# Attention and two gated feed-forward layers: output blocks in pairs and triples, and another route for the inverse rms

### Which function is being tuned?

```python
def _attn_ref(q, k, v, tau):                 # (4, 8, 576, 64)
    scores = scale * np.matmul(q, k.transpose(0, 1, 3, 2))
    thresh = np.max(scores, axis=-1, keepdims=True) - tau
    scores = np.where(scores >= thresh, scores, -1000000000.0)
    scores = scores - np.max(scores, axis=-1, keepdims=True)
    attn = np.exp(scores)
    attn = attn / (np.sum(attn, axis=-1, keepdims=True) + 1e-09)
    return np.matmul(attn, v).astype(np.float32)

def _moe_ref(x, w_gate, w_val, w_out, rms_g):  # 2304 tokens, 512 -> 1536 -> 512
    rms = np.sqrt(np.mean(x * x, axis=-1, keepdims=True) + 1e-06)
    xn = x / rms * rms_g
    g = xn @ w_gate
    silu = g * (1.0 / (1.0 + np.exp(-g)))
    val = xn @ w_val
    return (silu * val @ w_out).astype(np.float32)

# _moe2_ref: the same without the rms norm. reference: _moe2_ref(_moe_ref(heads joined of _attn_ref))
```

### Which lines change?

The lists of places put the output blocks in pairs in layer one and in triples in layer two. The inverse rms is stored and read back by ScalarE's DMA queue and no longer by SyncE's. The scaling of the next chunk's input moves: two of its eight pieces are at the end of unit 3, and the other six are spread over unit 4.

```diff
-PLACES = ({"first": (0, 0, 1, 1, 2, 3, 5, 6), "middle": (2, 3, 5, 6, 8, 9, 11, 12),
-           "last": (3, 5, 8, 9, 10, 11, 13, 13)},
-          {"first": (-1, -1, -1, -1, -1, -1, 2, 3, 4, 5, 6, 7), "middle": tuple(range(2, 14)),
-           "last": (3, 5, 7, 8, 9, 10, 11, 12, 12, 13, 13, 13)})
+PLACES = ({"first": (0, 0, 1, 1, 5, 5, 9, 9), "middle": (3, 3, 6, 6, 9, 9, 12, 12),
+           "last": (3, 3, 6, 6, 10, 10, 13, 13)},
+          {"first": (-1, -1, -1, -1, -1, -1, 4, 4, 4, 9, 9, 9), "middle": (3, 3, 3, 6, 6, 6, 9, 9, 9, 12, 12, 12),
+           "last": (3, 3, 3, 6, 6, 6, 10, 10, 10, 13, 13, 13)})
...
 # SyncE
-            def spread_rstd(K):
-                sp.wait_ge(s_rstd, K + 1)
-                with nc.allow_non_contiguous_dma("768 tokens, once a chunk"):
-                    sp.dma_start(r1.rearrange("t p -> p t"), rstd[:, :]).then_inc(s_r1, 16)
-                sp.wait_ge(s_r1, 16 * K)
-                sp.dma_start(rstd_all, r1.rearrange("t p -> (t p)").partition_broadcast(P)).then_inc(s_rstd_all, 16)
...
-                if u == 3 and K < CHUNKS - 1:
-                    spread_rstd(K + 1)
                 weights_ahead(2 * U + 2)
...
 # ScalarE
+            def store_rstd(K):
+                act.wait_ge(s_rstd, K + 1)
+                with nc.allow_non_contiguous_dma("768 tokens, once a chunk"):
+                    act.dma_start(r1.rearrange("t p -> p t"), rstd[:, :]).then_inc(s_r1, 16)
+
+            def spread_rstd(K):
+                act.wait_ge(s_r1, 16 * K)
+                act.dma_start(rstd_all, r1.rearrange("t p -> (t p)").partition_broadcast(P)).then_inc(s_rstd_all, 16)
...
+                scaled = u == 3 and K < CHUNKS - 1
...
                 silu_rest(U, 2)
+                if scaled:
+                    store_rstd(K + 1)
                 out_rows_hi(U, 1)
...
                 hidden_hi(U, 0)
+                if scaled:
+                    spread_rstd(K + 1)
...
 # VectorE: normalise_next(K + 1, e, k) scales piece (e, k)
 # before: (0, 0..3) in the second half of unit 3, (1, 0..3) in the first half of unit 4
-                if u == 3 and norm:
-                    normalise_next(K + 1, 0, 0)
                 hidden_first(U)
-                if u == 3 and norm:
-                    normalise_next(K + 1, 0, 1)
+                if u == 4 and norm:
+                    normalise_next(K + 1, 1, 2)
                 sum_three(U, 1)
+                if u == 4 and norm:
+                    normalise_next(K + 1, 1, 3)
...
                 hidden_rest(U, 3)
+                if u == 3 and norm:
+                    normalise_next(K + 1, 0, 0)
+                    normalise_next(K + 1, 0, 1)
# and in the first half of unit 4: (0, 2), (0, 3), (1, 0), (1, 1) where (1, 0) to (1, 3) stood
```

More of the change, by code:

```diff
@@ L1360, in unit @@
                 if u == 4 and norm:
-                    normalise_next(K + 1, 1, 0)
+                    normalise_next(K + 1, 0, 2)
                 if diffs:
@@ L1370, in unit @@
                 if u == 4 and norm:
-                    normalise_next(K + 1, 1, 1)
+                    normalise_next(K + 1, 0, 3)
                 if diffs:
@@ L1380, in unit @@
                 if u == 4 and norm:
-                    normalise_next(K + 1, 1, 2)
+                    normalise_next(K + 1, 1, 0)
                 if diffs:
@@ L1391, in unit @@
                 if u == 4 and norm:
-                    normalise_next(K + 1, 1, 3)
+                    normalise_next(K + 1, 1, 1)
                 if diffs:
@@ L1429, in unit @@
                     input_lo(K + 1, 0)
-                if u == 3 and norm:
-                    normalise_next(K + 1, 0, 2)
                 quadrant(U, 1, 2)
@@ L1438, in unit @@
                     input_lo(K + 1, 1)
-                if u == 3 and norm:
-                    normalise_next(K + 1, 0, 3)
                 quadrant(U, 1, 3)
```

### What does the profiler show before the change?

The page is one execution under the profiler, slowest core; times in us unless marked ns, Lnnn a source line. Parts: engine busy times, 40 slices in busy tenths (PEclk is TensorE's granted clock), DMA queues, the critical chain, the costliest instruction groups (busy, mean ns, idle before and its releaser), DMA issues.

```text
span 1222.1 us, 18966 instructions
## 1 busy us (share of the span) xinstructions
PE 1148.4 (94%) x6584; PEld 997.9 (82%) x6584; DVE 786.3 (64%) x1663; ACT 555.9 (45%) x1023; POOL 245.6 (20%) x297
## 2 busy tenths in 40 slices
PE   4899999997869989999999999999999999999997
PEld 3666666665558978999999999889989999899996
DVE  5788788786767767654575446777866545654542
ACT  4787777776545333442233222454334322432222
POOL 4787787785700000000000000000000000000000
PEclk9999999998989999999999999999999999999999
DMA  6444444443176647562737543397666745555431
GB/s 164 90 115 120 107 116 116 106 116 91 31 258 238 236 178 273 233 247 82 288 138 268 217 171 138 120 344 251 226 246 226 259 153 209 179 194 223 152 131 51
DMA packets 79333, 216.92 MB, mean 177 GB/s; under 512 B 27680, under 2 KB 42016, under 8 KB 70048
## 3 DMA queue, kind: packets, MB, share of 16 engines
q1 hardware_dynamic: 79104, 215.71, 52.0%
q10 hardware_dynamic: 160, 0.30, 0.1%
HBM read 148.93 MB, written 58.20 MB: 169 GB/s over the span
## 4 chain that ended last, share of the span: by engine, by line
PE 79%; DVE 7%; ACT 4%; DMA 4%; issue 3%; POOL 2%; SPq 1%; DVEq 0%; POOLq 0%
PE psum L722 13%; PE psum L723 12%; PE psum L724 12%; PE psum L620 7%; PE psum L641 5%; PE psum L591 4%; PE psum L763 4%; PE psum L764 4%; PE psum L761 4%; PE psum L749 4%; PE psum L748 4%; PE psum L747 4%; ACT probs_t L877 3%; DVE h_raw L1242 1%; DMA r<-rstd 1%
## 5 line engine op out<-in xcount | busy, mean ns | idle before, releaser
L722 PE MATMUL psum<-xs,w_ring 128*128 128x384 f32 x1008 | 346.6, 344 | 23.7 <-DVE three_sum L1242 6.0
L723 PE MATMUL psum<-xs,w_ring 128*128 128x384 f32 x1008 | 343.1, 340 | 0.0
L724 PE MATMUL psum<-xs,w_ring 128*128 128x384 f32 x1008 | 341.7, 339 | 0.0
L722 PEld LDWEIGHTS psum<-xs,w_ring 128*128 128x128 f32 x1008 | 190.4, 189 | 47.8 <-DVE silu L1242 11.7
L723 PEld LDWEIGHTS psum<-xs,w_ring 128*128 128x128 f32 x1008 | 190.5, 189 | 8.2
L724 PEld LDWEIGHTS psum<-xs,w_ring 128*128 128x128 f32 x1008 | 190.6, 189 | 0.0
L983 ACT ACTIVATE h_hi<-h_raw 128x384 fp32r<-128x384 f32 x144 | 75.6, 525 | 249.8 <-DVE h_raw L1273 136.3
L1130 DVE TENSOR_REDUCE neg_max<-psum 128x1 f32<-128x576 f32 x144 | 108.6, 754 | 61.7 <-PE psum L591 61.6
L591 PE MATMUL psum<-k_stack,q_stack 128*128 128x288 f32 (+2 forms) x672 | 128.2, 322 | 17.9 <-DVE q_stack L1117 10.1
L972 ACT ACTIVATE silu<-silu 128x384 f32<-128x384 f32 x108 | 56.5, 523 | 171.6 <-DVE silu L1242 171.6
L620 PE MATMUL psum<-ident,probs 128*128 128x128 f32 x656 | 110.2, 290 | 22.4 <-ACT probs_t L877 20.8
(11 more groups left out here) (91 smaller groups left out, 1681.4 us busy)
## 6 DMA issues: line engine op xcount, KB each, us to landing
w_ring<-w_parts SPq DMA_DIRECT2D x48, 1792.0 KB, 7.4
w_parts<-w_ring SPq DMA_DIRECT2D x24, 1792.0 KB, 6.8
wo_raw<-wo SPq DMA_DIRECT2D x36, 512.0 KB, 7.8
k_raw<-kT SPq DMA_DIRECT2D x30, 288.0 KB, 4.5
q_stack<-q_split SPq DMA_DIRECT2D x60, 144.0 KB, 2.5
w_raw<-wg SPq DMA_DIRECT2D x12, 512.0 KB, 7.9
w_raw<-wv SPq DMA_DIRECT2D x12, 512.0 KB, 8.2
y<-stage SPq DMA_DIRECT2D x3, 1536.0 KB, 7.2
```

Source lines behind the costliest of these rows:

```text
L722: pe.matmul(dst, w_hi, x_hi, start=(fresh and k == 0), stop=False, skip_group_check=True)
L723: pe.matmul(dst, w_hi, x_lo, start=False, stop=False, skip_group_check=True)
L724: mm = pe.matmul(dst, w_lo, x_hi, start=False, stop=(k == 1), skip_group_check=True)
```

### How long did it take before?

| quantity | value |
|---|---|
| median of 3 runs | 1223.79 us (1222.2 to 1224.23) |
| the profiled execution: its time, its span | 1224.25 us, 1222.1 us |
| mean granted TensorE clock | 0.989 |
| PE (TensorE matmul) busy | 1148.4 us, 94% |
| DVE (VectorE) busy | 786.3 us, 64% |
| ACT (ScalarE) busy | 555.9 us, 45% |
| PE in the chain that ended last | 79% of the span |
| idle before the first matmul line of a product (L722) | 23.7 us |

### Faster or slower?

The kernel now needs 0.82% more time.

The changed kernel takes 1233.9 us (median of 4 runs, 1232.2 to 1235.93) against 1223.32 us for the kernel before (4 runs): 1.0082 times as long, 95% interval 1.0069 to 1.0095. It is 10.6 us slower. The profiled execution is the fastest of the four, 1232.2 us with a span of 1229.7 us and a granted clock of 0.982; that of before spans 1222.1 us, so the two profiles are 7.6 us apart and the medians 10.6 us. Both have the same 18966 instructions, and TensorE's matmuls are busy about as long (1146.4 us against 1148.4). What changed is waiting. The lower mean clock is no effect of the change: the first 31 us, ahead of all that was changed, ran at a granted clock of 0.74 in this execution against 1.00 in that of before, which is about the whole difference of the means (0.982 and 0.989).

The account below looks back on a forecast made before the run. The prediction took TensorE as the bound in the two feed-forward layers, with its waits and joints to be won. Its terms, -6 - 5 + 2 - 3 + 7 = -5 us, gave 1218.8 us, range 1210 to 1229.

Parts of the forecast that it names:

- The inverse rms: VectorE's 8.0 us wait for it should vanish, applied at the unit's end with its own queue: about -6 us.
- The last units: In the six last units, blocks at place 6 cover TensorE's load waits for VectorE's silu sums: about -5 us.
- The first units of layer two: Three blocks at place 4 start the sum behind them later: about +2 us.
- Products in a row across the border: Five products without the block after place 2; ten weight-splitting units may each lose up to one block's length: +7 us.
- The joints: Fewer product-behind-block joints, four per unit in layer one, eight in layer two, 0.02 us each: counted -3 us.
- The strongest way to a slower time: VectorE left behind in every unit, 36 losing 0.5 us each: near 1230 us; chance of slower by over 0.2%: 0.24.

### Why the prediction of a faster kernel was wrong

The forecast was 1218.8 us, 5 us faster; the changed kernel took 1233.9 us, 10.6 us slower than before. There are two main causes. Layer two's triples alone cost 8.5 us (1231.76 against 1223.3 us). And the new way of the inverse rms turned a gain into a loss: the later scaling alone, with SyncE's queue kept, took 1215.99 us, 7.7 us faster, but with the store and the read moved to ScalarE's queue as well it took 1228.45 us, 5.2 us slower. Layer one's pairs alone cost 1.4 us. The three parts do not add up (8.5 + 1.4 + 5.2 = 15.1 against 10.6 us). One difference between them is known: the store of the second chunk took 16.4 us with the old places and 11.5 us with the new ones, with the weight load issued at another moment beside it, and unit 4 of that chunk was 30.75 us with the old places and 26.66 us with the new. Whether that is all of it stays open.

**The inverse rms, forecast -6 us, is the step that failed.** The forecast saw that VectorE's wait of 6.5 us and TensorE's stop of 4.6 us in the first chunk would go, and they did: that unit went from 30.41 to 23.81 us. It gave "some" back for ScalarE's wait and put no number to it; that VectorE's wait would vanish was wrong too, since 4.9 us of it stayed, a unit later. In fact the next unit grew from 23.97 to 29.42 us, and the same unit of the second chunk, where there had been no stop at all, from 23.38 to 26.65 us. In the second chunk the values were there 28.1 us behind the start of unit 3 in place of 16.3; the first scaling wanted them at 25.1 (read from the same scaling with SyncE's route). VectorE stood 3.1 us for them and TensorE 3.2 us behind it. Three things were missed.

- The time at which the store is issued. SyncE issued it at 420.5 us, 0.9 us behind the computation; ScalarE reaches it in its program at 427.4 us. In the second chunk it is issued 10.5 us into unit 3 in place of 2.0. That is 8.5 of the 11.8 us by which the values came later there. By itself this would have been hidden: with the same late issue but undisturbed transfers the values were there at 23.8 us, in time.
- The time that the small transfers take beside others. In the second chunk SyncE's own wait had kept its 1792 KB weight loads back until the store had landed and the read was issued: the store took 8.2 us and the read 6.1 us. From ScalarE's queue, with a weight load issued about at the same time, the store took 16.4 us with the old places and 11.5 us in the changed kernel. Holding SyncE until the store had landed brought it to 8.4 us, but the load then ran beside the read, which took 12.0 us; holding it until the read had landed gave 8.2 and 5.1 us, and 1220.35 us in all. A queue of its own gave the transfers no way of their own: GpSimd's queue, otherwise empty, was no better (read 8.7 us, 1228.94 us). The wait that the change was meant to remove looks like a case of the same: in the first chunk SyncE had sent a store of 1792 KB of weights 0.9 us ahead of the small store, which took 14.3 us; with nothing large sent near it, it took 8.3 to 8.4 us there from ScalarE's queue. The Trainium skill says something near this in "DMA: Bandwidth & Descriptors", section "Issuing engines are not separate DMA queues": transfers started by different engines end up on the same 16 DMA engines and interleave. The runs here agree in that another issuing engine did not keep the small transfers apart from the large ones, with the numbers just given.
- That ScalarE stands still, with all that is behind it in its program. It stood 5.3 and 6.0 us. Even with all of the scaling a unit later, so that the values were hardly waited for (1.6 us), the route through ScalarE cost 7.6 us against SyncE's (1224.49 us, +0.8, and 1216.06 us, -6.8), 6.1 us of it in unit 4 of the second chunk: ScalarE stood 9.8 us for a store that took 16.4 us, its h_hi was late, VectorE waited 5.1 us for that, and TensorE 4.2 us. In the first chunk of the same kernel it stood 4.0 us at no cost (unit 4 23.65 us against 23.64). What the 5.3 and 6.0 us of the changed kernel cost by themselves no run shows.

**The last units, forecast -5 us.** They gained 5.3 us as read from their lengths, so the reading of the silu chain was right for them: their loads' wait for silu fell from 7.2 to 1.7 us (the forecast's 11.0 us covered all units). But in layer one it was given back: the three units behind them grew by 3.5 us. With the new lists of the last units alone, 2.7 us came back there and the kernel gained only 2.4 us. TensorE reached the chunk's border earlier, and its first output block then waited 2.4 us in three places for h_lo, the low part of the hidden values. Most of the other 0.8 us is at the first unit of layer two, which does layer one's last output blocks: 25.18 us with the new last units alone, 26.19 us with all new places of layer one. The sum had stopped at the end of the unit that gained.

**The first units of layer two, forecast +2 us.** Chunks 2 and 3 lost 1.67 us each, 3.3 us: right in kind, too small. Placing three blocks behind product 4 delays product 5, so the chain of VectorE's and ScalarE's work behind it starts later; products 3 and 8 now start 0.6 and 1.0 us late.

**Products in a row across the border, forecast +7 us.** This held. In the units that build weights (two of layer one, four of layer two) product 3 started 1.2 to 1.3 us late, behind two_sum (VectorE's sum that empties product 1's bank), and these units are 6.4 us longer in all, because the block that had filled this time was moved behind product 3. The proof is the changed kernel with the first pair or triple of the middle units behind product 2 in place of product 3: 1221.68 us in place of 1233.9 us, with the wait for two_sum at 6.8 us in place of 16.4 us. It helped more than these 6.4 us: these units are 7.4 us shorter than in the changed kernel, and the stops of unit 4, behind the late inverse rms, also shrank by 4.2 us.

**The joints, forecast -3 us.** Each saved joint is worth its 0.02 us: layer one's free middle units are 0.17 us shorter. In layer two, products 7 and 8 now take 1.18 and 1.17 us in place of 1.06, which takes back 0.23 us in each unit, and these units came out 0.04 us longer. Over both layers the measured effect is -0.3 us.

**The strongest way to a slower time** named waits in every unit. It was not that: the units without weight building or border hardly changed (-0.2 to +0.4 us). The loss is in few units, and most of its distance from the forecast is in those that the forecast had counted as gains or had left at their old length.

Put as terms, by unit lengths of the profiles: inverse rms (units 3 and 4 of both chunks, with the places' part in them) +2.0 for -6, last units and the three behind layer one's -1.8 for -5, first units of layer two +3.3 for +2, joints -0.3 for -3, middle units that build weights +6.4 for +7. That is +9.6 us for -5; the inverse rms alone is 8 us of this miss.

### What carries over to other kernels?

A wait in a queue can be useful: it may keep large transfers away from a small one that somebody needs soon. Before moving a small transfer to an idle queue, look at what the old queue will then send in that time, and try moving its consumer later instead, which here was worth 7.7 us by itself. Be wary of a wait for a DMA in the middle of the program of an engine that feeds the bound engine (a stand of 4.0 us cost nothing here, one of 9.8 us cost 6.1), and look where that engine's instruction stands, not only at when its data are ready.

In this kernel with two PSUM banks in turn, where the filler work stood mattered more (12 us for one product's shift) than how it was grouped (0.02 us a joint): put it just ahead of the product whose bank is emptied late. And when a unit gets shorter, read the next one too, since what it waits for may not have become ready sooner.

The parts that gain can be kept together: SyncE's route, the scaling a unit later, the new places in the last units and pairs behind product 2 in layer one took 1212.33 us, 0.96% less than the kernel before (interval 0.81% to 1.1%).

### What did the runs show of the hardware?

- In the second chunk a store of 3 KB as 768 elements took 8.2 to 8.6 us where no weight load was issued within 3 us of it (SyncE's, ScalarE's and GpSimd's queue), 11.1 and 11.5 us with a load of 1792 KB issued 0.8 us ahead of it and 16.4 us with one issued 0.3 us behind it. A read of 384 KB to all partitions took 5.1 us with the loads held until it had landed, 6.1 us with two loads issued 0.4 and 0.9 us behind it, 8.7 us (GpSimd's queue) with one issued 0.4 us ahead of it and 12.0 us (ScalarE's) with one issued at the same moment.
- The lower granted clock followed the stop to wherever it was: 0.66 in 440 to 445 us before, behind a stop of 4.6 us, and 0.81 and 0.85 in 445 to 455 us after, behind one of 4.1 us. The length of the stop alone does not tell: the stop of 3.2 us in the second chunk's unit 4 did not lower it (590 to 616 us has a mean of 1.00), while with the middle units' first blocks one product earlier a stop of 2.0 us in the first chunk's unit 4 was followed by 0.71 in 450 to 455 us.
